# Low part of v in one fused VectorE instruction, and a fifth low part of the weights on GpSimd

**Profiler page.** One profiled execution on the slowest core, in us unless ns is written; L12 is line 12 of the kernel. 1 busy time (PEld: TensorE's weight loads), 2 busy tenths in 40 slices (PEclk: granted clock), 3 DMA queues, 4 the chain that ended last, 5 costly groups with the idle time before them and its releaser, 6 DMA issues.

```text
span 788.0 us, 21264 instructions
## 1 busy us (share of the span) xinstructions
PE 704.4 (89%) x7496; PEld 604.4 (77%) x7496; DVE 605.7 (77%) x1106; ACT 492.4 (62%) x892; POOL 433.8 (55%) x375
## 2 busy tenths in 40 slices
PE   3889898889999989999899899958899999999996
PEld 2568787877878878878788787857788888888885
DVE  5688988889889889898898998857756565655552
ACT  3388788877887888878878888754423222232321
POOL 2577978779788797797887977634010100100000
PEclk9999999999999999999999999987999999999998
DMA  4332233222432243223322322231110101001011
GB/s 150 90 106 64 77 88 108 81 60 75 113 82 75 60 105 105 60 75 92 103 75 60 101 64 47 47 108 48 62 27 15 27 13 27 21 19 27 13 27 27
DMA packets 41796, 51.68 MB, mean 66 GB/s; under 512 B 24672, under 2 KB 24672, under 8 KB 41760
## 3 DMA queue, kind: packets, MB, share of 16 engines
q1 hardware_dynamic: 41760, 51.18, 24.9%
HBM read 32.51 MB, written 4.72 MB: 47 GB/s over the span
## 4 chain that ended last, share of the span: by engine, by line
PE 58%; DVE 19%; issue 13%; DMA 4%; ACT 3%; SPq 2%; DVEq 1%; ACTq 0%; POOLq 0%; POOL 0%
PE h_ps L978 12%; PE y_ps L1099 11%; DVE chunk_max L675 9%; PE smax_ps L903 8%; PE st_ps L923 6%; PE st_ps L924 5%; DVE p_low L696 5%; PE pv_ps L946 4%; PE pv_ps L948 3%; PE pv_ps L947 3%; PE zt_ps L1079 2%; SPq L295 2%; DMA qT_low<-neg_max 1%; ACT qT_high L518 1%; PE tr_ps L883 1%
## 5 line engine op out<-in xcount | busy, mean ns | idle before, releaser
L675 DVE TENSOR_REDUCE chunk_max<-smax_ps 128x1 f32<-128x384 f32 (+1 forms) x480 | 248.1, 547 | 50.5 <-PE smax_ps L903 48.3
L531 ACT ACTIVATE p_high<-st_ps 128x576 f16<-128x576 f32 x288 | 190.8, 663 | 85.1 <-PE st_ps L924 82.0
L424 POOL TENSOR_TENSOR p_low<-p_pool,p_high 128x576 f16<-128x576 f32 x128 | 187.4, 1469 | 92.5 <-ACT p_pool L551 92.2
L903 PE MATMUL smax_ps<-kT_both,qT_high 128*128 128x384 f32 (+1 forms) x480 | 169.6, 386 | 28.6 <-DVE chunk_max L675 21.6
L923 PE MATMUL st_ps<-qT_high,kT_both 128*128 128x288 f32 x576 | 182.0, 327 | 4.9 <-DMA qT_low<-neg_max 3.6
L946 PE MATMUL pv_ps<-v_parts,p_high 128*128 128x65 f16 x1440 | 165.3, 196 | 16.5 <-DVE p_low L696 16.5
L696 DVE TENSOR_TENSOR p_low<-p_dve,p_high 128x576 f16<-128x576 f32 x160 | 173.1, 1083 | 3.6 <-ACT p_dve L551 3.6
L924 PE MATMUL st_ps<-qT_low,kT_one 128*128 128x288 f32 x576 | 164.8, 297 | 0.0
L946 PEld LDWEIGHTS pv_ps<-v_parts,p_high 128*128 128x128 f16 x1440 | 131.3, 99 | 41.8 <-DVE p_low L696 16.8
L947 PE MATMUL pv_ps<-v_parts,p_high 128*128 128x64 f16 x1440 | 162.8, 194 | 0.0
L948 PE MATMUL pv_ps<-v_parts,p_low 128*128 128x65 f16 x1440 | 161.9, 195 | 0.0
(11 more groups left out here) (84 smaller groups left out, 1153.3 us busy)
## 6 DMA issues: line engine op xcount, KB each, us to landing
k_raw<-in_k SPq DMA_DIRECT2D x32, 288.0 KB, 3.5
q_raw<-in_q SPq DMA_DIRECT2D x16, 576.0 KB, 4.0
v_raw<-in_v SPq DMA_DIRECT2D x32, 288.0 KB, 3.4
kT_one<-kT_both SPq DMA_DIRECT2D x32, 288.0 KB, 4.2
out<-y_sb SPq DMA_DIRECT2D x36, 128.0 KB, 2.3
qT_high<-qT_high SPq DMA_DIRECT2D x15, 288.0 KB, 3.1
qT_low<-neg_max SPq DMA_DIRECT2D x128, 0.5 KB, 2.0
w_in_raw<-in_w_in SPq DMA_DIRECT2D x1, 2048.0 KB, 7.8
```

What stands on the lines that cost most here:

```text
L424: nc.gpsimd.tensor_tensor(weights_of(p_low, r, t), p_pool[:, s, :], weights_of(p_high, r, t), ALU.subtract).then_inc(pool_low, 1)
L531: nc.scalar.activation(weights_of(p_high, r, t).rearrange("p (g c) -> p g c", g=2), scores_of(n, t), ACT.Exp, scale=SM_SCALE)
L675: nc.vector.reduce_max(chunk_max[0:rows, m.j % 2, j, c:c + 1], smax_ps[(NCH * QT * m.j + o) % 2][0:rows, 0:CW], AX.X).then_inc(smax_reduce ...
L903: nc.tensor.matmul(smax_ps[(NCH * QT * m.j + o) % 2][0:rows, 0:CW], qT_high[:, m.j % UH, j * P:j * P + rows], kT_both[:, m.j % 2, c * CW:( ...
```

**Old kernel.**

- time, median of 3: 788.64 us (788.2 to 789.94)
- profiled execution: 789.8 us, span of its profile 788.0 us
- mean granted clock of TensorE in it: 0.987
- busy: TensorE / VectorE / ScalarE / GpSimd: 704.4 / 605.7 / 492.4 / 433.8 us
- chain that ended last: TensorE 58%, VectorE 19%, issue 13%, DMA 4%, ScalarE 3%

**Computes.**

```python
# attention: batch 4, 8 heads, 1152 keys, 64 columns a head; pairs of queries are averaged (576 queries)
q_pool = q.reshape(B, H, S // 2, 2, D).mean(axis=3)
scores = 1 / sqrt(D) * q_pool @ k^T
attn = exp(scores - max) / (sum + 1e-9)
x = (attn @ v) -> [2304 tokens, 512]
# feed-forward
h = x @ w_in                       # [2304, 1024]
solu = h * softmax(h)
ln = layernorm(solu) * g_ln
out = ln @ w_out                   # [2304, 512]
```

**Change tried.** The high part of v stays on GpSimd (round_v), one instruction. The fp32 copy of the scaled v is gone; the low part is v * scale - high in one scalar_tensor_tensor on VectorE (low_v), which now also signals v_split. It stands in VectorE's list behind the eleventh smax tile and the low part of block 0. The low part of block 6 moves from VectorE to GpSimd, and low_part(n, 5) of VectorE stands one smax tile later.

```diff
-    POOL_LO = [1, 3, 4, 7]
+    POOL_LO = [1, 3, 4, 6, 7]
...
-        v_scaled = sb("v_scaled", [P, KT, D], fp32, attn)
...
-            def split_v(m):
+            def round_v(m):
...
                 pool.sem_inc(pool_pass, 1)
-                nc.gpsimd.tensor_scalar(v_scaled[:, :, :], v_raw[:, r], scale, 1.0, ALU.mult, ALU.mult)
-                nc.gpsimd.tensor_scalar(high, v_raw[:, r], scale, 1.0, ALU.mult, ALU.mult).then_inc(v_rounded, 1)
-                pool.wait_ge(v_rounded, m.count(lambda h: h + 1))
-                nc.gpsimd.tensor_tensor(low, v_scaled[:, :, :], high, ALU.subtract).then_inc(v_split, 1)
+                nc.gpsimd.tensor_scalar(v_parts[:, r, :, D:2 * D], v_raw[:, r], scale, 1.0,
+                                        ALU.mult, ALU.mult).then_inc(v_rounded, 1)
...
             def step(n):        # GpSimd
 
-                low_part(n - 1, 3)
+                low_part(n - 1, 4)
                 begin_projections(n, 1)
-                split_v(n)
+                round_v(n)
                 split_k(n + 3)
...
                 low_part(n, 2)
                 begin_projections(n, 2)
+                low_part(n, 3)
...
+            def low_v(m):
+
+                if not m.within(0, HEADS):
+                    return
+                r = m.j % 2
+                dve.wait_ge(v_rounded, m.count(lambda h: h + 1))
+                nc.vector.scalar_tensor_tensor(v_parts[:, r, :, 0:D], v_raw[:, r], v_scale[:, m.j % UH:m.j % UH + 1],
+                                               v_parts[:, r, :, D:2 * D], ALU.mult, ALU.subtract).then_inc(v_split, 1)
...
                 reduce_scores(n + 1, 11)
                 low_part(n, 0)
+                low_v(n)
                 reduce_scores(n + 1, 12)
...
                 reduce_scores(n + 2, 1)
+                reduce_scores(n + 2, 2)
                 low_part(n, 5)
-                reduce_scores(n + 2, 2)
                 reduce_scores(n + 2, 3)
                 begin_projections(n, 2)
-                low_part(n, 6)
                 reduce_scores(n + 2, 4)
```

More of the change, by code:

```diff
@@ L404, in split_v @@
                 r, scale = m.j % 2, v_scale[:, m.j % UH:m.j % UH + 1]
-                low, high = (v_parts[:, r, :, c * D:(c + 1) * D] for c in range(2))
                 pool.wait_ge(v_scale_ready, m.count(lambda h: h + 1))
```

**Outcome.** New time over old: 1.149, so slower.

The changed kernel takes 915.84 us (median of four, 903.22 to 923.75) against 789.29 us: ratio 1.149, 95% interval 1.140 to 1.159. By the medians it is slower by some 126 us, about six times the loss that was forecast.

A forecast was written before the change was run, and what follows sets the result against it. The prediction took SyncE's in-order list, held by a later v_split, to decide, with TensorE waiting for the doubling: 788.6 + 36 - 15, about 809 us, 8 times in 10 between 794 and 823.

The forecast's parts named there:

- the mechanism: SyncE's in-order list: later v_split holds the v load, then kT_one and the qT_high doubling, landing at 332.4 instead of 329.6.
- the stop itself: TensorE, in order, stands about 2.4 us for the doubling in each of 15 even heads: 36 us.
- the clock behind the stop: TensorE after a stop for the doubling: the prediction has no term for a slower clock.
- the other copies of the queue: SyncE's list behind the v load: kT_one counted only as 0.50 us of issue before the doubling; k and q loads unmentioned.
- the 15 us given back: Shorter waits in odd heads and VectorE getting ahead during the stall return perhaps 15 us of the 36.

**Why the prediction was right in direction and far too small.**

**The main cause** is the place of one signal, not the work that moved. SyncE issues its copies in order, and the load of the next v waits for v_split. The change moved that signal from GpSimd, early in a head, to VectorE, behind five score tiles and two low parts of the step. The copies behind that load were then late too. With only that signal delayed in the kernel before, no work moved, the kernel took 914.2 us; with the change kept and only the v load put behind the other copies, it took 791.4 us, against 789.3 before and 915.8 for the change. Both directions show the same cause. The Trainium skill, "DMA: Bandwidth & Descriptors", section "Anatomy of one DMA — SWDGE (gpsimd) path", says that DMA engines do not wait on semaphores and that any such wait is made by the issuing sequencer before dispatch; the trace agrees for SyncE's queue, since the three copies behind the v load went out within 1.7 us of its release.

**Right: the mechanism.** The prediction followed v_split, the signal that v is split, to the doubling (the copy of the turned queries to the other half of the partitions) and to TensorE, which waits for it in the 15 even heads that need one; the trace has all 15 stops. It had the fused instruction at 0.84 us (measured 0.81) and the doubling going out 0.9 us behind the v load (measured 1.0).

**Mis-sized: the stop itself.** It was put at 2.4 us, 36 us in all, with a landing 3.1 us after issue as before. The 15 stops measured 65.3 us, 4.4 us each. Before, the doubling went out 3 us after the other copies. Now it goes out in one bunch with the load of v and the copy of kT_one, and lands after 5.0 us; these 1.9 us more on top of 2.4 make nearly the whole stop.

**Missed: the clock behind the stop.** The prediction put it at nothing. In the head looked at TensorE stood still for 3.9 us and went on at full clock; 0.6 us later its granted clock was 0.50, 1.2 GHz, for about 3.4 us. The score matmul took 0.44 us there and 0.29 at 2.4 GHz, and the part of the step behind the stop grew by 1.7 us. With the doubling ahead of the v load the long stop went, and TensorE's busy time fell from 736.7 to 706.4 us for the same matmuls: 30 us. The Trainium skill, "TensorE: Matmul & The Clock Gate", section "HAM oscillation — how this bites in real kernels", tells of the same pattern, a wait for DMA in each turn of a loop after which TensorE works at half clock; the trace agrees in the half clock, 0.50, which here came 0.6 us after TensorE went on.

**Missed: the other copies of the queue.** Only the doubling was priced. The loads of k and q stand behind the v load as well; in the odd heads they go out just ahead of the copies of neg_max (the row maxima, which the next scores need), which then land after 3.4 us, not 2.0, and the first score of the next head waited 2.25 us. With only the doubling moved ahead of the v load the kernel took 819.5 us, 28 us more than with the v load behind all the copies. That the loads of k and q make up all of the 28 is not shown, since the copy of k (kT_one) also changed its place against the v load.

**Wrong: the 15 us given back.** The prediction set 15 us against the stops, from shorter waits in the odd heads and from VectorE getting ahead. In the changed kernel the steps of the odd heads shortened only from 15.8 to 15.4 us on average. With the v load put behind the other copies they took 14.97 us against 15.82 before, some 12 us less over 14 of them, but the even steps grew from 15.92 to 16.64, and the time was that of the kernel before within 1%. With block 6 alone moved to GpSimd the steps took 15.1 and 16.9 us and the kernel 793.1. So there is a gain in the odd heads, and the even heads take most of it back. In both runs ScalarE waits 14 times, 16 to 17 us in all, for GpSimd to free one of the two p_pool buffers (the blocks of weights whose low part GpSimd makes), which it never did before; that this is what lengthens the even heads is likely, and not shown.

**The sum that holds.** The profiled execution of the changed kernel spans 901.4 us. With the v load put last it spans 789.4, and of these 112 us 84 go with the doubling, its stop and its slow clock, and 28 with what else stood behind the v load. The waits add up to about the same. Against the 788.0 us before, the span grew by 113.4: the stops for the doubling are some 63 us of that, the waits for neg_max 11, and the 32 us that TensorE is busy longer with the same matmuls go with the slow clock.

**What to carry to other kernels.**

When an instruction that signals is moved to another engine, go through everything that waits for its semaphore, and then through everything that stands behind those waits in an in-order list; a list of copies is an engine like any other. Put the wait that is released last at the end of such a list. Price a copy that becomes late with what will then be in flight beside it, and price a long stop of TensorE with the slow stretch that follows it.

**What the runs showed of the hardware.**

- The same copy of 288 KB landed 3.1 us after issue when it went out 3 us behind the others and 5.0 us (4.7 to 5.7) right behind two others of 288 KB, with a DMA share of 0.87 to 0.92 in the head looked at. Copies of 0.5 KB went from 2.0 to 3.4 us beside the loads of k and q.
- After a stop of 3.9 us TensorE went on at full granted clock; 0.6 us later the clock was 0.50, for about 3.4 us, and it was full again by 329.5 us, with TensorE busy without a gap in between. In the kernel whose longest such stop for a copy was 2.5 us the mean clock was 0.981, against 0.939 in the changed kernel.
